# The first network in seven tiles of 2, 3, 3, 4, 4, 4 and 4 chunks instead of eight of 3

## The chip, the cores and the metric

One NeuronCore of one Trainium2 chip runs the whole program. The metric is device time in microseconds (us) of one execution. TensorE (PE) multiplies, VectorE (DVE) and ScalarE (ACT) do the elementwise work, GpSimd (POOL) one small operation per chunk, and SyncE (SP) issues nearly all DMAs.

## The reference

Three stages over 3072 tokens (4 sequences of 768) with 384 features, all in float32: a recurrence with 8 heads of 48, a gated network of 1536 hidden features after an RMS norm, and a second network of 2048.

```python
for t in range(S):                      # attention, per head
    state = f[:, :, t, :, None] * state + np.einsum('bhd,bhe->bhde', k[:, :, t], v[:, :, t])
    y[:, :, t] = np.einsum('bhd,bhde->bhe', q[:, :, t], state)

xn = x / rms * rms_g                    # first network
g = xn @ w_gate
silu = g * (1.0 / (1.0 + np.exp(-g)))
x = (silu * (xn @ w_val)) @ w_out

h = x @ w_in                            # second network
g = np.where(h >= 1, h, np.where(h <= -1, 0.0, (h + 1) ** 2 / 4))
return g @ w_out
```

## The kernel before

**Chunks and tiles.** The recurrence is computed in 24 chunks of 128 tokens (C), numbered 0 to 23, six to a sequence. The first network takes three chunks at a time, a tile of N = 384 tokens, so there are NT = 8 tiles. It goes through its 1536 hidden features in JB = 12 steps j. The second network works in six tiles of 512 tokens and 16 steps.

**A step of the first network.** Every product is made of three passes (high half by high half, low by high, high by low), since each float32 number is kept as two rounded parts, `high` and `low`. A step is `gate(i, j)` (9 matmuls into `gate_ps`), `value(i, j)` (9 into `val_ps`) and `project_out(i, j - 1)` (9 into `acc`), each matmul with a 128x128 weight and one column per token of the tile. ACT takes the sigmoid of the gate (`sigmoid_gate`), DVE multiplies (`use_gate`, `use_value`), ACT rounds (`round_h`) and DVE takes the rest (`rest_h`). `gate(i, j + 1)` needs `use_gate(i, j)`; `value(i, j + 1)` needs `use_value(i, j)`; `project_out(i, j)` needs both parts of h. There is one bank each for `gate_ps` and `val_ps`.

**Attention inside the tiles.** While PE works on tile i, the chunks of tile i + 1 are attended. The order is written by hand: a tile has 36 slots, three to a step (after `gate`, after `value`, after `project_out`), and each engine has a table that says what it does in which slot (`attention`; `second_tile` for the chunks worked on during the first tile). On PE a chunk is one block, `attend(n)`, with the scores of chunk n + 1 at its end, at slots 9, 18 and 26 (BLOCKS). Between `attend(n)` and `attend(n + 1)` this happens: ACT squares y of chunk n (`square_sum`), POOL makes the root, DVE normalises (`normalise`) and turns 32x32 blocks (`block_x`); SP then stores the blocks to memory (`store_x`), loads them back turned (`load_x`, four DMAs) and only then loads v of chunk n + 1 (`load_v`, two DMAs into the single buffers `v_sb` and `v_early`), all in order on one queue (`tile_moves`). `attend(n + 1)` waits for that v. ACT and DVE split the turned x into its parts (`round_x`, `rest_x`) for the next tile. k goes a like way (`block_kd`, `store_kd`, `load_kd`).

**Start.** Chunks 0, 1 and 2 are attended before the first matmul of the first network. Here PE turns x itself (`turn_x`), and `keep_warm` matmuls fill some of the gaps. The 12 weight blocks of 576 KB come through SP and are split on ACT and DVE (`split_wb`), 0 and 1 ahead of the first step, the others one per step of the first tile; in that tile PE also turns k (`turn_kd`) and x.

**End of the first network.** During the last tile ACT and DVE split the second network's weights (`split_wc`) as their space in `high` and `low` falls free, and x2 for its first tile of 512 tokens (`split_x2(0)`, in step 1). The outputs of each tile are copied out of `acc` by `copy_x2`.

## Time and profile before

| | |
|---|---|
| median of 3 runs | 940.39 us (940.36 to 940.61) |
| the profiled execution | 939.75 us |
| its span in the trace | 938.0 us |
| PE busy | 927.7 us, 99% of the span |
| DVE busy | 561.4 us, 60% |
| ACT busy | 333.3 us, 36% |
| first matmul of the first network | at 26.90 us |
| first matmul of the second network | at 541.00 us |

The span runs from the first to the last recorded instruction; the execution has 1.75 us outside it. The start times of consecutive groups of matmuls tell how far apart matmuls are issued (their pitch); the duration of one includes its way through the array and is longer. In a list in order of time, "x3" merges three instructions and gives the time from the first's start to the last's end. What stands in square brackets is the engine's idle time before the group, and what ended it.

### The profile page before, as it was taken

Reading aid. Unit: us, or ns where it says so; the run is one execution under the profiler, and the core shown is the slowest. Engines: PE = TensorE matmul, PEld = TensorE weight load, DVE = VectorE, ACT = ScalarE, POOL = GpSimd, SP = SyncE. Lnnn points to the kernel's source line nnn. Section 1 sums busy time; section 2 is a strip of 40 time slices with the busy share of each in tenths; the row PEclk is TensorE's granted clock in tenths of the full one; section 3 lists DMA queues with packets and bytes.
Section 4 is the critical chain, followed back from the end, with each engine's and each line's share of the span. In section 5 each row is a group of like instructions: output and inputs, shape, how many; then the busy total and the mean of one; then the engine's idle time right before and its main releaser. Section 6 shows DMA issues by size and latency. Waiting matters only on the chain.

```text
span 938.0 us, 19782 instructions
## 1 busy us (share of the span) xinstructions
PE 927.7 (99%) x7833; PEld 840.0 (90%) x7833; DVE 561.4 (60%) x1004; ACT 333.3 (36%) x586; POOL 15.0 (2%) x35
## 2 busy tenths in 40 slices
PE   7999999999999999999999999999999999999998
PEld 4899999999999999999999988888888888888886
DVE  8788666747657566666566565455455445555453
ACT  4543333223223223323234443333333333333433
POOL 1000000000000000000000000000000000000000
PEclk9999999999999999999999999999999999999999
DMA  6731342232333423332322300000000000000000
GB/s 238 262 120 54 111 123 86 81 106 90 93 96 94 131 67 111 103 95 81 115 101 89 97 1 1 1 34 0 0 34 0 34 0 0 34 0 0 34 1 35
DMA packets 50273, 64.43 MB, mean 69 GB/s; under 512 B 13888, under 2 KB 41152, under 8 KB 50240
## 3 DMA queue, kind: packets, MB, share of 16 engines
q1 hardware_dynamic: 50096, 63.84, 21.5%
q8 instruction: 24, 0.39, 0.2%
q10 hardware_dynamic: 144, 0.13, 0.0%
q14 instruction: 9, 0.07, 0.0%
HBM read 50.97 MB, written 12.98 MB: 68 GB/s over the span
## 4 chain that ended last, share of the span: by engine, by line
PE 96%; issue 3%; DVE 0%; POOL 0%; ACT 0%; POOLq 0%; DVEq 0%
PE gate_ps L567 16%; PE val_ps L567 16%; PE acc L643 14%; PE acc L589 11%; PE gate_ps L631 10%; PE val_ps L631 10%; PE acc L647 7%; PE acc L593 5%; PE pair_ps L441 2%; PE y_ps L482 2%; PE y_ps L498 2%; PE pair_ps L487 1%; PE acc L658 0%; DVE low L1142 0%; PE pair_ps L424 0%
## 5 line engine op out<-in xcount | busy, mean ns | idle before, releaser
L860 ACT ACTIVATE raw<-raw,columns 128x512 f32<-128x512 f32 x96 | 69.4, 723 | 155.2 <-DVE raw L1218 155.2
L643 PE MATMUL acc<-high 128*128 128x512 f32 x282 | 109.7, 389 | 0.0
L643 PE MATMUL acc<-high,low 128*128 128x512 f32 x282 | 109.7, 389 | 0.0
L799 ACT ACTIVATE act_buf<-gate_ps 128x384 f32<-128x384 f32 x96 | 47.2, 491 | 139.3 <-PE gate_ps L567 139.3
L589 PE MATMUL acc<-high,low 128*128 128x384 f32 x288 | 96.2, 334 | 0.0
L589 PE MATMUL acc<-high 128*128 128x384 f32 x288 | 96.2, 334 | 0.0
L804 ACT ACTIVATE high<-h_buf 128x384 fp32r<-128x384 f32 x96 | 50.5, 526 | 122.9 <-DVE h_buf L1156 122.9
L867 ACT ACTIVATE high<-qd 128x512 fp32r<-128x512 f32 x96 | 60.7, 632 | 73.1 <-DVE qd L1223 73.1
L1218 DVE TENSOR_SCALAR raw<-val_ps 128x512 f32<-128x512 f32 x48 | 33.2, 691 | 76.9 <-PE val_ps L631 76.9
L647 PE MATMUL acc<-low,high 128*128 128x512 f32 x282 | 79.2, 389 | 0.0
L1156 DVE TENSOR_TENSOR h_buf<-val_ps,h_buf 128x384 f32<-128x384 f32 x96 | 53.5, 557 | 38.5 <-PE val_ps L567 37.9
L1150 DVE TENSOR_TENSOR h_buf<-gate_ps,act_buf 128x384 f32<-128x384 f32 x96 | 52.5, 547 | 37.8 <-ACT act_buf L799 37.8
L1218 DVE TENSOR_SCALAR raw<-gate_ps 128x512 f32<-128x512 f32 x48 | 33.1, 689 | 61.9 <-PE gate_ps L631 61.7
L1166 DVE TENSOR_TENSOR low<-qd,high 128x512 fp32r<-128x512 f32 x96 | 65.7, 685 | 5.7 <-ACT high L867 5.1
L567 PE MATMUL gate_ps<-high 128*128 (+1 forms) x288 | 67.8, 343 | 0.8 <-issue 0.6
L567 PE MATMUL val_ps<-high 128*128 (+1 forms) x288 | 67.0, 340 | 0.0
L567 PE MATMUL val_ps<-high,low 128*128 (+1 forms) x288 | 65.6, 335 | 0.0
L567 PE MATMUL gate_ps<-high,low 128*128 (+1 forms) x288 | 65.5, 334 | 0.0
L567 PE MATMUL gate_ps<-low,high 128*128 (+1 forms) x288 | 65.4, 334 | 0.0
L593 PE MATMUL acc<-low,high 128*128 128x384 f32 x288 | 65.4, 334 | 0.0
L567 PE MATMUL val_ps<-low,high 128*128 (+1 forms) x288 | 65.4, 334 | 0.0
L643 PEld LDWEIGHTS acc<-high 128*128 128x128 f32 x282 | 52.9, 188 | 11.3
(139 smaller groups left out, 1778.2 us busy)
## 6 DMA issues: line engine op xcount, KB each, us to landing
raw<-qkf_dram SPq DMA_DIRECT2D x22, 770.0 KB, 4.5
x_all<-wb_dram SPq DMA_DIRECT2D x12, 576.0 KB, 4.5
kd_turn_dram<-after SPq DMA_DIRECT2D x18, 256.0 KB, 2.9
kd<-kd_turn_dram SPq DMA_DIRECT2D x72, 64.0 KB, 2.0
v_sb<-v_dram SPq DMA_DIRECT2D x22, 192.0 KB, 2.5
v_early<-v_dram SPq DMA_DIRECT2D x22, 192.0 KB, 2.5
out_dram<-x_all SPq DMA_DIRECT2D x5, 768.0 KB, 3.8
x_turn_dram<-x_all SPq DMA_DIRECT2D x18, 192.0 KB, 1.9
```

The source lines that it names most:

```text
L567: mm = pe.matmul(bank[:, 0:N], wb_part(w, j, part, k), x[:, par, k, :], start=(k == 0 and x is x_hi and w is w_hi), stop=(k == KM - 1 and ...
L589: pe.matmul(acc[:, m, 0:N], wb_part(w, j, 2, m), h_hi[:, j % 2, :], start=(j == 0 and w is w_hi), stop=False)
L593: mm = pe.matmul(acc[:, m, 0:N], wb_part(w_hi, j, 2, m), h_lo[:, j % 2, :], start=False, stop=(j == JB - 1))
L631: mm = pe.matmul(t[:, 0:N2], wc_part(w, j, 0, k), x[:, (i + 1) % 2, k, :], start=(k == 0 and x is x2_hi and w is w_hi), stop=(k == KM - 1 ...
L643: pe.matmul(acc[:, m, 0:N2], wc_part(w, j, 1, m), h2_hi[:, j % 2, :], start=(j == 0 and w is w_hi), stop=False)
L647: mm = pe.matmul(acc[:, m, 0:N2], wc_part(w_hi, j, 1, m), h2_lo[:, j % 2, :], start=False, stop=(j == JC - 1))
L860: nc.scalar.activation(act2_buf[:, j % 2, :], act2_buf[:, j % 2, :], ACT.Square, bias=half_col[:, :], scale=0.5).then_inc(square_ready, 1)
L867: nc.scalar.activation(h2_hi[:, j % 2, :], h2_buf[:, j % 2, :], ACT.Copy)\
L1150: nc.vector.tensor_tensor(h_buf[:, j % 2, :], gate_ps[:, 0:N], act_buf[:, :], ALU.mult)\
L1156: nc.vector.tensor_tensor(h_buf[:, j % 2, :], val_ps[:, 0:N], h_buf[:, j % 2, :], ALU.mult)\
L1166: nc.vector.tensor_tensor(h2_lo[:, j % 2, :], h2_buf[:, j % 2, :], h2_hi[:, j % 2, :].bitcast(F32), ALU.subtract).then_inc(g_lo_ready, 1)
L1218: nc.vector.tensor_scalar(act2_buf[:, j % 2, :], t[:, 0:N2], 1.0, -1.0, ALU.min, ALU.max)\
```

## The change

The first network is cut into seven tiles of 2, 3, 3, 4, 4, 4 and 4 chunks (SIZES), so of 256, 384, 384 and four times 512 tokens. The constants that were NT, CT and N become tables and the helpers `begin`, `width` and `half`. There are 7 times 12 steps of 27 matmuls in place of 8 times 12, and each matmul has 256, 384 or 512 columns.

- **x buffers.** The two buffers of x parts become a ring of 7 chunks. A tile of four takes chunks 0 to 3 or 3 to 6, so two tiles in a row share chunk 3; `round_x(i, 3)` therefore waits for the last `value` of tile i - 1. In the ring the columns of one tile lie in runs of 128. The host puts the chunks back in order (ORDER).
- **Attention.** Two chunks, not three, are attended ahead of the first network, three (2, 3, 4) during tile 0, three (5, 6, 7) during tile 1 by the new table `attention_3`, and four each during tiles 2 to 5 by `attention_4`. Tile 2 has 384 tokens and carries the four chunks of tile 3; tiles 3, 4 and 5 have 512 and are a loop. The blocks stand at slots 7, 14, 20 and 27 in `attention_4` and at 12, 20 and 27 in `attention_3`.
- **Chunk 5.** Its k and q are decayed in slots 0 to 4 of tile 1 rather than at the end of tile 0.
- **Start.** `split_wb(0)` moves ahead of `rest_x(0, 0)`, `turn_x(0)` ahead of the `keep_warm`. SP loads raw data of chunk 2 as soon as chunk 0 has given its buffer free.
- **Handover.** x2 of the second network's first 512 tokens is split in two pieces, three chunks in step 1 of the last tile and the fourth (`split_x2_last`) behind the last step's weight splits, since the space is the shared chunk's.
- **Small things.** `copy_x2` of a tile stands at that tile's end on ACT. `act_buf` is gone: the sigmoid is written to `h_buf`, whose second half lies in a part of the output array.

```diff
+SIZES = 2, 3, 3, 4, 4, 4, 4
+BEGIN = tuple(sum(SIZES[:i]) for i in range(len(SIZES) + 1))
+TILES = len(SIZES)
+LOOP = 3
+FIRST = SIZES[0]
+CARRIED = BEGIN[2]
+RING = 7
+ORDER = [BEGIN[i] + (c + 3 * ((i + 1) % 2) if k == 4 else c) % k for i, k in enumerate(SIZES) for c in range(k)]
+SC = S // C
...
+BLOCKS_3 = 12, 20, 27
+BLOCKS_4 = 7, 14, 20, 27
+STAGE, STAGES = 3, 5
...
+        x_hi, x_lo = (x[:, NX:NX + RING * DM].rearrange("p (c k t) -> p c k t", k=KM, t=C) for x in (high, low))
...
+        def begin(i):
+            return BEGIN[i] if isinstance(i, int) else (i - LOOP) * SIZES[LOOP] + BEGIN[LOOP]
+
+        def width(i):
+            return C * SIZES[i if isinstance(i, int) else LOOP]
+
+        def half(n, c):
+            return (n if isinstance(n, int) else c) % 2
+
+        def x_tile(x, i, k):
+
+            chunks, odd = width(i) // C, (i + 1) % 2
+            return x[:, bass.ds((RING - 4 if chunks == 4 else RING - 3) * odd, chunks), k, :]
+
+        def x_chunk(x, i, c):
+
+            return x[:, (i + 1) % 2 * (RING - 3) + c if c < 3 else c, :, :]
...
+                def tile_moves(n, chunks, last=False):
...
+                    for c in range(1, chunks):
+                        store_kd(n + c)
+                        sp.wait_ge(qd_ready, n + c + 1)
+                        load_raw(n + c + 1)
+                        load_kd(n + c)
+                        store_x(n + c - 1)
+                        load_x(n + c - 1)
+                        sp.wait_ge(y_made, n + c)
+                        load_v(n + c)
...
+                    attend(0, 0)
+                    turn_kd(1, acc[:, 1, :])
+                    score_alone(1, 1)
+                    turn_x(0, turned_x[0])
+                    keep_warm(WARM_SCORES)
+                    attend(1, 1)
+                    keep_warm(WARM_LAST)
+                    turn_x(1, turned_x[1])
...
+                def attention_4(i, slot):
+                    n = begin(i)
                     if slot == 1:
                         score_alone(n, 0)
-                    elif slot == BLOCKS[0]:
+                    elif slot == BLOCKS_4[0]:
                         attend(n, 0, scores_next=True)
-                    elif slot == BLOCKS[1]:
+                    elif slot == BLOCKS_4[1]:
                         attend(n + 1, 1, scores_next=True)
-                    elif slot == BLOCKS[2]:
-                        attend(n + 2, 2)
+                    elif slot == BLOCKS_4[2]:
+                        attend(n + 2, 2, scores_next=True)
+                    elif slot == BLOCKS_4[3]:
+                        attend(n + 3, 3)
...
+                    elif c == 3:
+                        act.wait_ge(val_made, i * JB)
...
+                def split_x2_last():
+
+                    act.wait_ge(val_made, TILES * JB)
+                    nc.scalar.activation(x2_hi[:, 1, RING - 4, :, :], x2_chunks[:, 0, RING - 4, :, :], ACT.Copy)\
+                        .then_inc(x2_hi_ready, 1)
...
+                    elif slot == 8:
+                        update_state(n)
+                    elif slot == 9:
+                        normalise(n)
+                        decay_state(n + 1, 1)
+                    elif slot == 10:
+                        decay_after(n + 2)
+                    elif slot == 11:
+                        block_x(n)
+                        decay_k(n + 2, 2)
+                        decay_upto(n + 2, 2)
+                        block_kd(n + 2)
+                    elif slot == 12:
+                        decay_q(n + 2, 2)
...
+                    elif slot == 16:
+                        normalise(n + 1)
+                        decay_state(n + 2, 2, 1 if isinstance(i, int) else (i - LOOP) % 2)
+                    elif slot == 17:
+                        block_x(n + 1)
+                        decay_after(n + 3)
...
+                    elif slot == 22:
+                        update_state(n + 2)
+                        decay_state(n + 3, 3)
+                    elif slot == 23:
+                        normalise(n + 2)
+                        block_x(n + 2)
+                    elif slot == 27:
+                        rest_x(i, 2)
...
+                decay_state(1, 1)
...
-                decay_k(2, 2, raw_first[2])
-                decay_upto(2, 2, raw_first[2])
+                split_wb(0)
+                rest_x(0, 0, turned_x[0])
                 update_state(1)
-                decay_q(2, 2, raw_first[2])
-                decay_state(0, 2)
+                decay_after(2)
                 normalise(1)
-                mask_scores(2)
-                rest_x(0, 0, val_ps)
-                split_wb(0)
-                update_state(2)
-                rest_x(0, 1, gate_ps)
-                normalise(2)
+                rest_x(0, 1, turned_x[1])
                 split_wb(1)
-                rest_x(0, 2, val_ps)
+                decay_k(2, 0)
                 gated_mlp(0, 1, split=True, attention=second_tile)
-                with dve.Fori(1, NT - 1) as i:
-                    gated_mlp(i, i + 1)
-                gated_mlp(NT - 1, None)
+                gated_mlp(1, 2, attention=attention_3)
+                gated_mlp(2, 3, attention=attention_4)
+                with dve.Fori(LOOP, TILES - 1) as i:
+                    gated_mlp(i, i + 1, attention=attention_4)
+                gated_mlp(TILES - 1, None)
```

**Order on DVE between two attention blocks.** In the loop of the kernel before, from the `mask_scores` (L1002) that follows the block at slot 9, whose next block is nine slots later. L1150, L1156 and L1161 are `use_gate`, `use_value` and `rest_h`, L983 is `block_x`.

```order
L1002 TENSOR_TENSOR scores<-pair_ps,causal 128x768
L1150 TENSOR_TENSOR h_buf<-gate_ps,act_buf 128x384
L1154 REGISTER_ALU
L1156 TENSOR_TENSOR h_buf<-val_ps,h_buf 128x384
L1009 TENSOR_TENSOR state<-pair_ps,decayed 128x192
L1015 SCALAR_TENSOR_TENSOR xs<-y_ps,columns,g_rows 128x384
L983 STREAM_TRANSPOSE x_all<-xs 128x3x4x32
```

The same place in the changed kernel, in tile 2, from the `mask_scores` (L1087) after the block at slot 7, whose next block is seven slots later. L1309, L1316 and L1323 are `use_gate`, `use_value` and `rest_h`, L1068 is `block_x`.

```order
L1087 TENSOR_TENSOR scores<-pair_ps,causal 128x768
L1309 TENSOR_TENSOR h_even<-gate_ps,h_even 128x384
L1316 TENSOR_TENSOR h_even<-val_ps,h_even 128x384
L1094 TENSOR_TENSOR state<-pair_ps,decayed 128x192
L1100 SCALAR_TENSOR_TENSOR xs<-y_ps,columns,g_rows 128x384
L1079 TENSOR_TENSOR decayed<-state,whole 128x192
L1323 TENSOR_TENSOR low<-h_even,high 128x384
L1018 SCALAR_TENSOR_TENSOR after<-raw,restart_words 128x515
L1309 TENSOR_TENSOR x_all<-gate_ps,x_all 128x384
L1316 TENSOR_TENSOR x_all<-val_ps,x_all 128x384
L1068 STREAM_TRANSPOSE x_all<-xs 128x3x4x32
```

`block_x` has moved behind the second `use_value` after the block, where it stood behind the first.

**Order on DVE at the end of the first network.** Before, from the last `use_gate` on; L1204 is `split_wc`, L1218 the second network's first operation.

```order
L1150 TENSOR_TENSOR h_buf<-gate_ps,act_buf 128x384
L1156 TENSOR_TENSOR h_buf<-val_ps,h_buf 128x384
L1204 TENSOR_TENSOR low<-qd,high 128x768
L1204 TENSOR_TENSOR low<-scores,high 128x768
L1161 TENSOR_TENSOR low<-h_buf,high 128x384
```

In the changed kernel; L1368 is `split_wc`, L1382 is `split_x2_last`.

```order
L1309 TENSOR_TENSOR x_all<-gate_ps,x_all 128x512
L1316 TENSOR_TENSOR x_all<-val_ps,x_all 128x512
L1368 TENSOR_TENSOR low<-qd,high 128x768
L1368 TENSOR_TENSOR low<-scores,high 128x768
L1382 TENSOR_TENSOR low<-x_all,high 128x384
L1323 TENSOR_TENSOR low<-x_all,high 128x512
```

The new split stands behind two weight splits and ahead of the last `rest_h`. `hidden(0, 0)`, the second network's first nine matmuls, waits for it; in the kernel before what it waits for was made in step 1.

## Rows read from the trace of the kernel before

**Rows 1.** The page, parts 1 and 2: PE busy; PE's granted clock in 40 slices.

```profile
PE 927.7 (99%) x7833; PEld 840.0 (90%) x7833; DVE 561.4 (60%) x1004; ACT 333.3 (36%) x586; POOL 15.0 (2%) x35
...
PEclk9999999999999999999999999999999999999999
```

**Rows 2.** Timeline of PE: start, us, engine, line; 18 matmuls of 384 columns between.

```profile
299.74 0.68 PE L567 MATMUL gate_ps<-high 128*128 x3
...
302.86 0.33 PE L589 MATMUL acc<-high 128*128 128x384 f32 x1
```

**Rows 3.** Chain of waits, second network: start, us, what; 18 matmuls of 512 between.

```profile
616.28 2.04 PE val_ps L631 x9
620.36 2.04 PE gate_ps L631 x9
```

**Rows 4.** Timeline of PE in the start: four matmuls of 128 columns.

```profile
12.60 0.65 PE L424 MATMUL acc<-ident,kd 128*128 128x128 f32 x4
```

**Rows 5.** Busy time by stretch: first tile (nearly all), then one loop tile.

```profile
26.90:84.03 57.13, 56.97 (x712) 54.46 (x712) 46.49 (x82) 28.45 (x49) 1.11 (x2) 1.00 0.46 159
...
275.19:340.33 65.14, 65.14 (x758) 63.55 (x757) 41.61 (x84) 19.58 (x43) 1.67 (x3) 1.00 0.32 97
```

**Rows 6.** Timeline of the start: second and third attention block, normalise, first gate matmul.

```profile
16.52 0.87 PE L482 MATMUL y_ps<-wide,qd 112*32 112x96 f32 x32 [0.32 <-DVE scores L1002]
...
20.45 1.12 PE L540 MATMUL acc<-causal,ident 128*128 128x512 f32 x2
21.41 0.49 PE L508 MATMUL gate_ps<-ident,xs 128*128 128x128 f32 x3
21.83 0.87 PE L482 MATMUL y_ps<-wide,qd 112*32 112x96 f32 x32
...
25.05 0.62 DVE L1015 SCALAR_TENSOR_TENSOR xs<-y_ps,columns,g_rows 128x384 f32<-128x384 f32 x1 [1.06 <-POOL columns L411]
...
26.90 0.41 PE L567 MATMUL gate_ps<-high 128*128 128x384 f32 x1 [0.63 <-issue]
```

**Rows 7.** Timeline of PE, DVE and SP's queue from one attention block to the next.

```profile
306.08 0.87 PE L482 MATMUL y_ps<-wide,qd 112*32 112x96 f32 x32
...
308.77 0.79 PE L567 MATMUL val_ps<-high 128*128 x3
...
310.73 0.56 DVE L1156 TENSOR_TENSOR h_buf<-val_ps,h_buf 128x384 f32<-128x384 f32 x1 [0.41 <-PE val_ps L567]
...
312.11 0.58 DVE L983 STREAM_TRANSPOSE x_all<-xs 128x384 f32<-128x384 f32 x1
...
312.78 0.36 SPq L293 DMA_DIRECT2D x_turn_dram<-x_all  x1
...
317.42 0.37 SPq L265 DMA_DIRECT2D v_early<-v_dram  x1
...
323.04 0.87 PE L482 MATMUL y_ps<-wide,qd 112*32 112x96 f32 x32
```

**Rows 8.** The tile `v_early`: time from its DMAs' issue to their landing.

```profile
DMA to landing us min/median/max: 2.4/2.5/5.9
```

**Rows 9.** SP's queue in the last, unrolled tile: store of x, second load of v.

```profile
443.05 0.36 SPq L293 DMA_DIRECT2D x_turn_dram<-x_all  x1
...
447.20 0.43 SPq L265 DMA_DIRECT2D v_early<-v_dram  x1
```

**Rows 10.** Groups of DVE by shape, whole run: busy, mean ns of one.

```profile
L1142 DVE TENSOR_TENSOR low<-x_all,high 128x1152 fp32r<-128x1152 f32 x12 | 16.2, 1350 | 0.2
L1150 DVE TENSOR_TENSOR h_buf<-gate_ps,act_buf 128x384 f32<-128x384 f32 x96 | 52.5, 547 | 37.8 <-ACT act_buf L799 37.8
L961 DVE TENSOR_TENSOR kd<-raw,after 128x256 f32<-128x256 f32 x23 | 9.6, 419 | 0.9 <-PE pair_ps L441 0.9
L1223 DVE TENSOR_TENSOR qd<-gate_ps,raw 128x512 f32<-128x512 f32 x48 | 33.2, 691 | 10.7 <-ACT raw L860 10.7
L1204 DVE TENSOR_TENSOR low<-qd,high 128x768 fp32r<-128x768 f32 x3 | 2.8, 949 | 0.0
```

More of the change, by code:

```diff
@@ L100, in build @@
         raw = sb("raw", [P, RW])
-        raw_first = [raw] + [staging[:, c * RW:(c + 1) * RW] for c in range(CT - 1)]
+        x2_chunks = x2_all[:, :, :].rearrange("p k (i c t) -> p i c k t", c=N2 // C, t=C)
+        unwritten = [staging[:, (k + 1) * T - N2:(k + 1) * T] for k in range(KM)]
+        h_buf = h_even, unwritten[0]
+        raw_second = staging[:, 0:RW]
         v_sb = sb("v_sb", [P, 2, NP, D])
@@ L131, in build @@
         ident = sb("ident", [P, P])
[L134 removed]
+        v_second = [staging[:, o:o + DM] for o in (RW, RW + DM)]
         act2_buf = raw[:, 0:2 * N2].rearrange("p (i n) -> p i n", i=2)
@@ L372, in _ @@
                 store_kd(CARRIED)
-                with sp.Fori(2, NT - 1) as i:
-                    tile_moves(i * CT)
-                tile_moves((NT - 1) * CT, last=True)
+                for i in range(2, LOOP + 1):
+                    tile_moves(begin(i), SIZES[i])
+                with sp.Fori(LOOP + 1, TILES - 1) as i:
+                    tile_moves(begin(i), SIZES[LOOP])
+                tile_moves(begin(TILES - 1), SIZES[-1], last=True)
                 stages = len(wc_stages)
@@ L819, in gated_mlp @@
                             attention(following, 3 * j)
-                        if j == 0 and not split:
-                            copy_x2(i - 1)
                         if j > 0:
@@ L1076, in attention, with attention_3 @@
-                def attention(i, slot):
-                    n = i * CT
-                    if slot == 1:
+                def attention_3(i, slot):
+                    n = begin(i)
+                    if slot == 0:
+                        decay_after(n)
+                    elif slot == 1:
+                        decay_k(n, 0)
+                    elif slot == 2:
+                        decay_upto(n, 0)
+                    elif slot == 3:
+                        decay_q(n, 0)
+                        block_kd(n)
+                    elif slot == 4:
+                        decay_state(n, 0)
+                    elif slot == 6:
+                        mask_scores(n)
+                    elif slot == 8:
```

558 lines of the change are left out of this document (311 added, 247 removed).

## Prediction

> **What bounds the kernel now.** I read the page first, then busy time by stretch, then the chain of waits and the timelines. [...] The loop tiles have no gap at all, 65.14 busy of 65.14 us, with DVE at 41.6 [rows 5]. So the time is the sum of what PE issues, plus the start. What the change can save is the fixed part of a matmul and exposed time in the start; what it can lose is a wait on PE where now there is none. The question is therefore how much cover each producer has today, and how much it keeps.
>
> **Matmul pitch.** 18 matmuls of 384 columns take 302.86 - 299.74 = 3.12 us, 173.3 ns each [rows 2]; 18 of 512 take 4.08 us, 226.7 ns [rows 3]. The difference of 53.4 ns for 128 columns is 0.417 ns a column, which leaves 13.3 ns that no column pays for. The columns of the first network stay the same in sum (24 chunks times 12 steps times 27 weights); the matmuls fall from 8 x 12 x 27 = 2592 to 7 x 324 = 2268. The saving is 324 x 13.3 ns = 4.3 us. Matmuls of 256 columns don't occur in the trace: by the line they have a pitch of 120 ns. Above, the nearest row is four of 128 columns in 0.65 us [rows 4]; with 0.27 us for the last one that is 127 ns each, so a load of weights could hold 256 columns to about 127 as well, 324 x 7 ns = 2.3 us dearer; below, no row excludes the 107 ns that the columns alone take, 4.3 us cheaper. I take the line, which two rows make and one of 128 columns hardly contradicts.
>
> [...]
>
> **Start.** Before, the third attention block starts at 21.83 and the first gate matmul at 26.90, 5.07 later, over y, the root, normalise at 25.05, the turn and the rounding [rows 6]. Now the second block is the last one. It began at 16.52, held by its scores' mask. DVE loses the 1.2 us scan of chunk 2 ahead of that mask but PE gets `turn_x(0)` and one keep-warm of 0.96 us (20.45 to 21.41) ahead of the block, so it starts at about 16.2. The same 5.07 behind it gives 21.3, so **-5.6 us**. Weight block 0 is no longer behind the raw data of chunk 2 and block 1 is issued some 3 us earlier, so their splits don't hold it. On the other side the chunk that leaves the start is attended inside the stream: 18 such chunks become 19. One costs (65.14 - 324 x 0.1733) / 3 = 3.0 us [rows 2, 5], so **+3.0 us**.
>
> **First tile.** PE's part falls to 324 x 0.120 = 38.9 us plus three chunks of 3.0 and their turns (21 matmuls of 128 columns, 2.6 us), 50.5 us. DVE now does 46.5 us in 57.1 [rows 5]. In the narrower tile it has ten weight splits of 1.35, 36 gate operations of 256 columns at 0.42 (the row with 256 columns) and some 17 us of attention (what the other terms leave of 46.5, and the rest of chunk 4) [rows 10]: 45.6 us, or 90%. This isn't even. Steps 4 and 5, and 7 and 8, hold two splits (2.7), six gate operations (2.5) and of a chunk everything from `decay_k` to the mask (5.6), 10.8 us, against 54 x 0.12 + 1.0 for scores + 0.9 for turns = 8.4 on PE. The slack from a gate's end to the next gate is 18 x 0.12 less sigmoid, latency and `use_gate`, 1.2 us. So each pair costs PE about 1.2, and step 0 half a microsecond where `use_gate` now stands behind a split and `decay_k(2)`: less what the even steps give back, **+2.2 us**, with 0 and 5 as bounds.
>
> **The v loads.** A block of attention ends at A = 308.77; DVE's `use_value` starts at A + 1.96, 0.27 behind the value's last matmul, `block_x` at A + 3.34, the store of x at +4.01 and the second load of v at +8.65 [rows 7]. It lands 2.5 later [rows 8], at A + 11.15. The next block starts at A + 14.27 [rows 7], so today 3.1 us cover it. From the start of `block_x` to v it is 7.8 us, and 7.3 where SP's code is unrolled (447.20 - 443.05 in place of 4.64) [rows 9].
> Now the blocks stand closer and `block_x` is further behind. In tile 2, which has 384 columns and four chunks and unrolled SP code, the first block is followed by 63 matmuls, 10.9 + 0.13 = 11.05 us, and `block_x` by the order stands behind the second `use_value`: 27 matmuls 4.81, +0.27, +0.47 = 5.55; v at 12.87. PE waits 1.8. Second block: 54 matmuls, 9.49; `block_x` at 3.99, v at 11.3; 1.8. Third: 11.05, with `normalise` ahead of `block_x`, v at 11.95; 0.9. The fourth has 16 slots. The second block of tile 1 (slots 20 to 27) is like the third, 0.9. In the 512-column tiles DVE's `use_value` takes 0.69 [rows 10]: first block, 63 x 0.2267 + 0.13 = 14.4 against 27 x 0.2267 + 0.13 + 0.27 + 0.60 + 7.81 = 14.9; second, 12.4 against 12.9; third, 14.4 against 13.5. So 0.5 twice in tiles 3 and 4, and nothing in tile 5, whose SP code is unrolled. Sum: tile 1 **+0.9**, tile 2 **+4.5**, tiles 3 and 4 **+2.1 us**. If the load takes 0.5 less or more, the seven waits are 3.4 less or more.
>
> **Shared chunk and handover.** `round_x(i, 3)` waits for the last value, and DVE's `rest_x` stands ahead of the last `use_gate`: 0.20 + 0.52 + 0.52 + 0.55 + 0.05 = 1.85 us to the next tile's gate. The nine matmuls that cover it take 1.56 in tile 2 (**+0.3**) and 2.04 in the others, where `use_gate` takes 0.69: 1.99, covered by a hair. At the end of the last tile DVE does `use_value` (0.27 + 0.60), two weight splits (2 x 0.87, their pitch), then the new split (0.55): 3.2 us against 2.04 on PE: **+1.1 us**. These three operations' durations are in [rows 10]. The other moves (chunk 5's decay, `copy_x2`) lie in steps with more slack than they take, and cost nothing while DVE is at 72% or less in those tiles.
>
> **Sum.** -5.6 - 4.3 + 3.0 + 2.2 + 0.9 + 4.5 + 2.1 + 0.3 + 1.1 = **+4.2 us**. The profiled execution's 939.75 becomes 943.9, the median 940.39 becomes 944.6.
>
> **Rivals.**
> 1. *The cover holds.* DVE and v come in time everywhere, as now where PE never waits in a loop tile [rows 5]. Then only -5.6 - 4.3 + 3.0 = -6.9 is left: 933.5 us. For it speaks that all cover is 3 us or more today; against it that the 7.3 us from `block_x` to v are four DMA trips on one queue and can't shrink with the tile. It decides by the gap between blocks in tile 2: faster if these waits are under 1 us in sum. Chance 0.13.
> 2. *Only the 384-column tiles wait.* Their 5.7 us and the handover's 1.1 stay, the others fall below what I can resolve: -6.9 + 6.8, 940.3 us. Chance 0.22.
> 3. *DVE bounds the first tile and falls behind in tile 2 as well*, where it has 48.9 us in about 68 and four chunks' bursts: another 2 to 6 us, 948.5. Chance 0.11.
> 4. *Runs of 128 cost.* The x operand now lies in runs of 128 columns for 7 x 12 x 18 + 864 = 2376 matmuls. No row shows such an operand at this width. Each ns would be 2.4 us; at 5 ns the time is 956. Chance 0.04.
> [...]
>
> **How the numbers follow.** The forecast itself, all waits within a factor of one and a half, has the other 0.49, and its own range is 941.5 to 948. The range for 8 in 10 leaves out rivals 1, 4 and 5 and the outer end of 3: 937.5 to 949.5. A change of 0.2%, 1.9 us, is about what a measurement of this kernel can tell from none. Faster is rival 1, rival 5 and a quarter of rival 2, 0.20; same is most of the rest of rival 2 and the forecast's low end, 0.22; slower 0.58.
>
> **What would show it.** The first gate matmul at 21.3 us; 256-column matmuls 120 ns apart; PE waiting at the attention blocks of tile 2 for `v_sb` or `v_early`, 1.8, 1.8 and 0.9 us, and 0.5 at two blocks in tiles 3 and 4; a wait of 1.1 ahead of the second network for `low`; PE idle of about 2 us in steps 4 to 8 of the first tile. PE's busy share would fall from 99% by about 1 point. The prediction is wrong if v lands well under 7 us after `block_x` starts, if DVE's bursts in the first tile reach PE much more or not at all, or if the pitch at 256 columns isn't near 120.

## The result, and the profile after

The changed kernel takes 963.07 us (median of 4, 960.5 to 964.0) against 940.38: a ratio of 1.0234, 95% interval 1.0222 to 1.0246. Slower was right, the size was not: +22.7 us where +4.2 was forecast, 13.6 above the top of the range. The profiled execution took 962.73 with a span of 961.0, 23.0 more than before.

The page of the changed kernel, parts 1 to 4 (busy time, granted clock, DMA queues, chain):

```profile
PE 930.0 (97%) x7500; PEld 788.0 (82%) x7500; DVE 555.9 (58%) x971; ACT 329.2 (34%) x561; POOL 15.4 (2%) x35
...
PEclk9999999999999999999999999999999999999999
...
q8 instruction: 55, 0.90, 0.4%
...
PE 91%; issue 4%; DMA 3%; SPq 1%; DVE 1%; POOL 0%; ACT 0%; DVEq 0%; POOLq 0%; ACTq 0%
```

PE is now at 97% where it was at 99% [rows 1]. The chain of waits has one stranger: DMA, which the prediction expected. Its "issue", in which PE waits for nothing that the profile shows, is 4%. The other stranger is in the queues: 55 packets of instructions, 0.90 MB, so 16 KB each. The page of before has less than half of them, and 3% of "issue", so "issue" alone hardly tells the two kernels apart:

```profile
q8 instruction: 24, 0.39, 0.2%
...
PE 96%; issue 3%; DVE 0%; POOL 0%; ACT 0%; POOLq 0%; DVEq 0%
```

The timeline of PE of the changed kernel, first network (start, us, line, tile, in brackets the idle time before it and what ended it), shows where its idle time is:

```profile
21.93 0.36 PE L597 MATMUL gate_ps<-high 128*128 128x256 f32 x1 [0.63 <-issue]
...
25.78 0.59 PE L597 MATMUL gate_ps<-high 128*128 128x256 f32 x3 [1.46 <-DVE h_even L1309]
...
115.07 0.62 PE L597 MATMUL gate_ps<-low,high 128*128 128x384 f32 x2 [1.55 <-issue]
...
126.09 0.87 PE L500 MATMUL y_ps<-wide,qd 112*32 112x96 f32 x32 [1.04 <-issue]
...
160.75 0.79 PE L597 MATMUL gate_ps<-low,high 128*128 128x384 f32 x3 [0.89 <-issue]
...
171.33 0.87 PE L500 MATMUL y_ps<-wide,qd 112*32 112x96 f32 x32 [1.99 <-issue]
...
185.57 0.87 PE L500 MATMUL y_ps<-wide,qd 112*32 112x96 f32 x32 [1.90 <-issue]
...
190.81 0.92 PE L459 MATMUL pair_ps<-qd,kd 64*64 64x64 f32 x12 [2.65 <-issue]
...
219.87 0.47 PE L597 MATMUL gate_ps<-high 128*128 128x512 f32 x1 [0.26 <-DVE x_all L1309]
...
254.84 0.87 PE L500 MATMUL y_ps<-wide,qd 112*32 112x96 f32 x32 [0.48 <-DMA v_early<-v_dram]
...
313.32 1.38 PE L597 MATMUL val_ps<-high 128*128 x3 [2.29 <-issue]
...
404.38 0.94 PE L597 MATMUL val_ps<-high 128*128 x3 [2.28 <-issue]
...
563.58 0.47 PE L661 MATMUL gate_ps<-high 128*128 128x512 f32 x1 [1.11 <-DVE low L1382]
```

Three kinds stand here. The rows at L500 are the forecast waits for v at the head of an attention block; with those left out above they are 1.04 in tile 1, 1.99, 1.90 and 1.05 in tile 2, and 0.29 to 0.92 twice in each of tiles 3 to 5, 9.4 us. In tiles 1 and 2 the profile puts them down to "issue"; that they are waits for v is read from when v lands (the third load of `v_early` in tile 2 is issued at 202.2 and takes 2.6, PE goes on at 205.03) and from the first run below, in which they are gone. The rows at 115, 160 and 190 sit inside a run of matmuls, where the code has no wait at all. Those at 313 and 404 are the first matmul behind the jump back of PE's loop over tiles 3 to 5. These five are 9.7 us, and before has none of them.

Busy time of PE by stretches of 2 us in the same kernel (us, PE busy, granted clock, DMA share, GB/s):

```profile
190.00:192.00 2.00, 1.19 (x13) 0.68 0.02 5
192.00:194.00 2.00, 2.00 (x7) 0.50 0.03 8
194.00:196.00 2.00, 2.00 (x12) 0.97 0.00 0
312.00:314.00 2.00, 0.68 (x2) 0.90 0.12 31
314.00:316.00 2.00, 2.00 (x6) 0.50 0.19 46
316.00:318.00 2.00, 2.00 (x35) 0.75 0.21 62
```

Behind three of the gaps (190, 313, 404) the granted clock falls from 1.00 to 0.50 of full speed for 3.4 us. Page and mean clock (0.995) hardly show it. A fall costs 1.6 to 1.7 us, 4.9 in all: tile 4, for one, lasts 91.06 us from its first value matmul to the next tile's; 1.10 of that is waits for v and 2.28 the gap at the jump, which leaves 87.68. The same tile takes 86.01 in the run with the value load first, less its gap, where no fall stands behind the jump.

### The profile page after: what moved, and what is told of

It is laid out like the page before. It is cut to its first block, busy times and chain, and to the rows that moved or that the text cites. A ratio compares the mean times of both kernels' runs of the same rounds, so it can differ in the third digit from the quotient of the medians.

```text
span 961.0 us, 18720 instructions
## 1 busy us (share of the span) xinstructions
PE 930.0 (97%) x7500; PEld 788.0 (82%) x7500; DVE 555.9 (58%) x971; ACT 329.2 (34%) x561; POOL 15.4 (2%) x35
## 4 chain that ended last, share of the span: by engine, by line
PE 91%; issue 4%; DMA 3%; SPq 1%; DVE 1%; POOL 0%; ACT 0%; DVEq 0%; POOLq 0%; ACTq 0%
PE gate_ps L597 15%; PE val_ps L597 15%; PE acc L673 13%; PE gate_ps L661 10%; PE val_ps L661 10%; PE acc L619 9%; PE acc L677 7%; PE acc L623 4%; PE pair_ps L459 2%; PE y_ps L500 2%; PE y_ps L516 2%; DMA v_early<-v_dram 1%; DMA x_turn_dram<-x_all 1%; SPq L322 1%; PE pair_ps L505 1%
## 5 line engine op out<-in xcount | busy, mean ns | idle before, releaser
L619 PE MATMUL acc<-high 128*128 128x512 f32 (+2 forms) x252 | 90.0, 361 | 0.0
L619 PE MATMUL acc<-high,low 128*128 128x512 f32 (+2 forms) x252 | 89.3, 358 | 0.0
L597 PE MATMUL gate_ps<-high 128*128 (+3 forms) x252 | 66.7, 373 | 2.4 <-DVE h_even L1309 1.5
L597 PE MATMUL val_ps<-high 128*128 (+3 forms) x252 | 64.4, 364 | 4.6 <-issue 4.6
L597 PE MATMUL gate_ps<-low,high 128*128 (+3 forms) x252 | 63.7, 360 | 2.4 <-issue 2.4
L597 PE MATMUL val_ps<-low,high 128*128 (+3 forms) x252 | 64.3, 364 | 0.0
L597 PE MATMUL val_ps<-high,low 128*128 (+3 forms) x252 | 63.9, 362 | 0.0
L597 PE MATMUL gate_ps<-high,low 128*128 (+3 forms) x252 | 63.7, 361 | 0.0
L623 PE MATMUL acc<-low,high 128*128 128x512 f32 (+2 forms) x252 | 63.1, 358 | 0.0
L677 PEld LDWEIGHTS acc<-low,high 128*128 128x128 f32 x282 | 52.9, 188 | 11.0
```

Of the source, the lines that this page charges most:

```text
L597: mm = pe.matmul(bank[:, 0:width(i)], wb_part(w, j, part, k), x_tile(x, i, k), start=(k == 0 and x is x_hi and w is w_hi), stop=(k == KM - ...
L619: pe.matmul(acc[:, m, 0:width(i)], wb_part(w, j, 2, m), h_hi[:, j % 2, 0:width(i)], start=(j == 0 and w is w_hi), stop=False)
L623: mm = pe.matmul(acc[:, m, 0:width(i)], wb_part(w_hi, j, 2, m), h_lo[:, j % 2, 0:width(i)], start=False, stop=(j == JB - 1))
L677: mm = pe.matmul(acc[:, m, 0:N2], wc_part(w_hi, j, 1, m), h2_lo[:, j % 2, :], start=False, stop=(j == JC - 1))
```

## Experiments

Two questions: are the gaps and falls a follow-up of the v waits or a thing of their own, and if so, of what? The instruction packets point to PE's code. In the stretch from 160 to 480 us, where the loop over tiles runs, the DMA queues of before and then of the changed kernel are:

```profile
q1 hardware_dynamic: 33409, 30.32, 31.5%
```

```profile
q8 instruction: 31, 0.51, 0.7%
```

Before has no instruction queue there at all; the changed kernel loads 31 instruction packets. From one jump back to the next (308.8 to 399.7 us) these are nine packets:

```profile
q8 instruction: 9, 0.15, 0.7%
```

PE's branch instruction at the loop's end shows the same. Its three executions are the two jumps back and the way out. First the kernel before (six executions), then the changed one:

```profile
L681 PEldq COMPARE_BRANCH  x6: 76/208/238, 160.3 to 485.9; - x6
```

```profile
L713 PEldq COMPARE_BRANCH  x3: 76/4172/4179, 308.7 to 490.6; - x3
```

(Least, median and greatest duration in ns.) A jump back takes 0.21 us before and 4.2 us after. PE sees 2.3 of the 4.2, since the jump is reached at 308.7 while matmuls issued ahead of it run until 311.04.

### The value load first

```diff
                         load_kd(n + c)
-                        store_x(n + c - 1)
-                        load_x(n + c - 1)
                         sp.wait_ge(y_made, n + c)
                         load_v(n + c)
+                        store_x(n + c - 1)
+                        load_x(n + c - 1)
```

> The changed kernel with one thing moved: SyncE issues the value load of a chunk (v_sb, v_early) ahead of the move of xs (store_x, load_x) and no longer behind it. Theory A (two separate causes): the waits of the update and score-value matmuls for v_sb and v_early, 9.4 us in sum in the changed kernel (1.0 in tile 1, 5.0 in tile 2, 0.5 to 0.9 at two chunks of each later tile), go, and what takes the rest of the loss (gaps of 2.3 us at each jump back of the tile loop, gaps of 1 to 2.7 us in straight code, and about 2 us at half clock behind them) stays: 953 to 955 against 963.1. Theory B (the gaps and the clock falls are a follow-up of the v waits, PE arriving late at the loop's end with its buffers full): the gaps at the jumps and the falls go as well, 936 to 942. Theory C: SyncE's queue is not what holds v back; the waits stay or move to the tensors that are now behind it, 960 to 965.

The run took 945.51 us (944.4 to 947.4), ratio 1.0052 [1.0036, 1.0069]: between A and B, so neither is right as it stands. All v waits are gone. The gap at 190 shrank to 0.60, and those in the straight code of tiles 1 and 2 (1.52, 0.86) and at both jumps stayed:

```profile
301.44 0.93 PE L597 MATMUL val_ps<-high 128*128 x3 [2.35 <-issue]
...
389.73 0.94 PE L597 MATMUL val_ps<-high 128*128 x3 [2.28 <-issue]
```

But the clock does not fall behind them:

```profile
298.00:300.00 2.00, 1.09 (x5) 1.00 0.21 57
300.00:302.00 2.00, 0.56 (x3) 1.00 0.10 27
302.00:304.00 2.00, 2.00 (x23) 1.00 0.27 73
```

So the order on SyncE's queue is worth 17.6 us by the medians. Of the 17.1 between the profiled executions 9.4 are waits, 2.1 the gap at 190, 4.9 half clock, and 0.7 a start and a first tile that were shorter in this one. The jump gaps are a cause of their own. One of the four executions, the slowest with 947.42, had a mean granted clock of 0.996 where the others had 1.0, so a fall can come without the waits too.

### Size of the loop body

Theory F, a guess from the changed kernel's trace: a body beyond some size has its instructions loaded again in each pass (nine packets from jump to jump there), and PE stands at each jump back (2.29 and 2.28 us there). With about 2 us for a fall of the clock behind each gap, an estimate from the same trace, that is 4.3 us a jump, 21.5 for the five jumps in the kernel before; with 940.4 and the 15.7 us of added work that is 977.6 for the block twice. Rival R takes register arithmetic for the cause and not the length. The test is the kernel before, with the score block of every chunk in PE's loop computed two or three times:

```diff
-                    for a in range(NP // 2):
+                    for a in list(range(NP // 2)) * (1 if isinstance(n, int) else 2):
```

(with 3 for the second run.)

> The kernel before, with the score block of every chunk inside PE's loop of tiles computed twice (same result): 18 more blocks of 32 matmuls, 0.87 us each, 15.7 us of pure work. The loop body grows from 757 matmuls to 853; the changed kernel's has 896. [...] Rival R (register arithmetic of the run-time operand addresses that the change brought, nothing to do with size): 956.1 and no gap, whatever the size.

> The same with the score block three times: 31.3 us of pure work, a loop body of 949 matmuls, more than the 896 of the changed kernel. Theory F: gaps of about 2.3 us at 5 jumps and clock falls behind them, instruction packets all through the loop, 940.4 + 31.3 + 21.5 = 993. Rival R (register arithmetic): 971.7, no gaps, no instruction packets between 160 and 480 us.

They took 972.48 us (977.6 forecast) and 987.03 (993). An added block cost 0.66 us, not 0.87 (tile 65.13 us before, 66.44 with two blocks more, in the run further down), so the pure work is 11.8 and 23.6 us. The rest, some 20, is what Theory F put at 21.5. Timeline of PE with the block twice:

```profile
166.82 0.79 PE L567 MATMUL val_ps<-high 128*128 x3 [2.45 <-issue]
...
236.59 1.04 PE L567 MATMUL val_ps<-high 128*128 x3 [2.39 <-issue]
...
307.97 0.78 PE L567 MATMUL val_ps<-high 128*128 x3 [2.44 <-issue]
...
379.17 0.79 PE L567 MATMUL val_ps<-high 128*128 x3 [2.28 <-issue]
...
450.46 0.78 PE L567 MATMUL val_ps<-high 128*128 x3 [2.37 <-issue]
```

Five jumps, five gaps, 42 instruction packets in the loop's stretch, nine from each jump to the next, and a fall of the clock behind four. With the block three times there are five such gaps as well, a fall behind two, and six gaps of 0.22 to 0.52 us inside the tripled block. No v wait, no change of the tiling: the kernel before can be made to do it by nothing but a longer body.

### Straight code

PE's `Fori` over tiles replaced by a Python loop, in before, in after, and in after with the value load first:

```diff
-                with pe.Fori(LOOP, TILES - 1) as i:
+                for i in range(LOOP, TILES - 1):
```

In the kernel before, a wait on `kdT_ready`, which a chunk with a run-time number doesn't have, is also kept off the chunks that are now written out.

> The kernel before with PE's loop over tiles 1 to 6 written out straight, so that no jump back and no run-time operand address is left on PE in the first network; the work is the same. Theory F: instruction packets go on to 480 us, no gap of 2.3 us at the tiles' ends, but gaps where the data queues keep the DMA engines full: 941 to 950. Rival R (registers and jumps cost, straight code is free): 938 to 940.6, no gaps.

> The changed kernel with PE's loop over tiles 3 to 5 written out straight: no jump back left in the first network; the value loads stay behind the move of xs. Theory F (a loop body beyond some size is fetched again at each jump back and PE stands 2.3 us there; straight code is fetched ahead): the gaps of 2.29 and 2.28 us at tiles 4 and 5 go, and with them the two falls of the clock behind them (about 2 us each), since no run has shown a fall there without such a gap: 963.1 - 8.6 = 954.5, 952 to 957. The gaps in straight code of tiles 1 and 2 (1.55, 0.89, 2.65 us) stay. Theory G (straight code costs as well, where v loads and moves keep the DMA engines busy): new gaps of 0.5 to 2.6 us in tiles 4 and 5 take their place, 957 to 965.

> The changed kernel with both edits: PE's loop over tiles 3 to 5 written out straight, and the value load issued ahead of the move of xs. The two gaps at the jumps that the run with the value load first still shows (2.35 and 2.28 us) go: 945.5 - 4.6 = 940.9, 939.5 to 942. Theory G (gaps in straight code take their place): 943 to 946. The straight-code gaps of tiles 1 and 2 (1.5, 0.9, 0.6) stay in both.

Before, straight: 940.54, ratio 1.0001 [0.9991, 1.0010], 30 instruction packets from 160 to 480 us and not one gap. Only PE's code was written out here, so the packets on this queue are PE's. Loading code ahead cost nothing there; Theory F's 941 to 950 was too dear. After, straight: 957.28, at the foot of Theory G's range and 0.3 above the top of Theory F's; the gaps at the jumps and the falls behind them are gone, but PE's clock now falls at 171 and 188 (the second time for about twice as long), beside waits of 2.26 and 2.03 for v, and one new gap of 0.96 came in tile 5. Straight with the value load first: 940.64, ratio 1.0003 [0.9994, 1.0013], as forecast (940.9). Its tiles 3 and 4 take 85.6 us each with nothing waiting.

### Size or place

The next two kernels contradict a limit on size. First, fewer matmuls in after (with the value load first):

```diff
                     for p in range(NP):
-                        for s in range(C // QW):
-                            q = slice(s * QW, (s + 1) * QW)
-                            pe.matmul(y_heads[q, :, p, :], qd[0:PR, half(n, c), p, q],
+                        pe.matmul(y_heads[:, :, p, :], qd[0:PR, half(n, c), p, :],
...
```

> The changed kernel with the value load first, and the four query slices of each product of the state (y_heads from wide) computed by one matmul of 128 stationary columns in place of four of 32: PE's loop body falls from 896 matmuls to 800 (757 fit in the kernel before, 853 didn't), and a block of 32 matmul records that takes 0.87 us becomes one of 8. Such a block then costs between 0.22 us (27 ns each, as now) and 0.87 (four times as long each), 19 chunks. Theory F with the limit above 800: no gap at the two jumps, 945.5 - 4.6 = 940.9 and from 0 to 12 less for the shorter block, so 929 to 941. Limit below 800: gaps of 2.3 us stay, 933 to 945.5.

Then before with the block twice in two of three chunks:

```diff
-                    for a in range(NP // 2):
+                    for a in list(range(NP // 2)) * (2 if not isinstance(n, int) and c in (1, 2) else 1):
```

> The kernel before with the score block computed twice for the chunks 1 and 2 of each tile of PE's loop and once for chunk 0: a body of 821 matmuls, 12 more blocks of 0.87 us, 10.4 us of pure work. It narrows where Theory F's limit lies (757 within, 853 beyond). Within: 940.7 + 10.4 = 951.1 and no gap at the jumps. Beyond: five gaps of 2.4 us and falls of the clock behind some, 963 to 967.

The first, 954.89, is above both forecasts and worse than without the edit: each jump costs two gaps (2.17 + 1.83, 2.41 + 1.60) and the clock falls behind both, for about twice as long as in the changed kernel. The second, 948.47, has no gap and no instruction packet in the loop, though its body is the larger. The traces give the length of a body as PE's records from one jump to the next. In the first run these are 804 matmuls, as many weight loads, 15 waits, 41 register operations and the branch, 1,665 in all; in the second 820, 820, 12, 35 and 1, so 1,688. A matmul of the code stands there as two records, one in f32 as four: the 16 that make a product of the state are 32 matmuls and 32 weight loads in the trace of the changed kernel. (Where the expectations count 757, 853 and 896 matmuls in a body, the traces have 756, 852 and 900.)

What differs is where the body begins. Theory P counts blocks of 256 instructions. In straight code the traces have 257 records of PE from one packet of 16 KB to the next in the kernel before (7,448 over 29 packets, 160 to 480 us), and 254 in the changed one written out, both with its own order of loads and with the value load first (6,605 over 26, 6,848 over 27). Where a block begins no trace shows: the places past a multiple of 256, 252 and 93 for these two bodies, are the author's estimate from the kernel's code. That made Theory P, and a test that changes nothing but the place:

```diff
                 def first_attention():
+                    for _ in range(140):
+                        pe.wait_ge(consts_ready, 7)
```

(120 of them in the first run. Two of these waits make one instruction: the traces have 60 and 70 more.)

> The run with the small body (value load first, four query slices in one matmul, 954.9 us) with 60 more wait instructions on PE at its very start, where PE stands for its first data; each is on a semaphore long passed, so they do nothing. Counted in PE's instructions (two for a matmul, four for one in f32, one for a wait or a register operation), its loop body has 1,665 and began at number 5,116, which is 252 past a multiple of 256; it now begins 56 past one. Where instruction packets were loaded they were of 16 KB, and straight code took 6.2 of them for a body of 1,560 instructions, so a packet holds about 256. Theory P (PE keeps 7 such blocks; what counts is how many blocks the body touches, its size and its place): before 1,560 from 93 on touches 7 and is kept; 1,688 from 93 on touches 7 and was kept; 1,752 from 93 on touches 8 and was reloaded; 1,665 from 252 on touches 8 and was reloaded; 1,665 from 56 on touches 7 and is kept. So the gaps at both jumps (2.2 + 1.8 and 2.4 + 1.6) and the two falls of the clock behind them go: 939 to 943, and no instruction packets inside the loop. Theory R (the register operands of this loop's x slices, or its size above 1,660 with them, force the reload wherever it lies): 954 to 956, gaps as before.

> The kernel before with the score block twice for chunks 1 and 2 in PE's loop (948.5 us, no gap at the jumps, no instruction packets in the loop), with 70 more wait instructions on PE at its very start: the same body of 1,688 instructions now begins 163 past a multiple of 256 and no longer 93. Theory P: it now touches 8 blocks in place of 7, so it is reloaded in each pass: about 8 or 9 packets a tile, five gaps of 2.3 us at the jumps and falls of the clock behind some: 960 to 967. Any theory in which size alone or the kind of instruction decides: 948 to 949.5, no gap.

In the gaps and the packets both came out as Theory P says; in time both lie above their ranges (939 to 943, 960 to 967), because the waits at the start weren't free. The small body, moved by 60 instructions, has no gap at the jumps and 6 packets in the stretch from 210 to 480 us where it had 25, all 6 in the first pass. It takes 945.29 us, of which the waits at the start cost 4.5 (first gate matmul at 26.80 for 22.33), so 940.8 without them. The 1,688 instructions, moved by 70, went from 948.5 to 973.47. Of these 25 us (26.4 between the profiled executions), 8.2 lie in the start (35.91 for 27.68, where a gap of 1.82 and a fall of the clock come on top of the waits), 12.4 are these gaps, and most of the rest is half clock behind three of them:

```profile
175.07 1.32 PE L569 MATMUL val_ps<-high 128*128 x3 [2.46 <-issue]
...
245.74 0.78 PE L569 MATMUL val_ps<-high 128*128 x3 [2.50 <-issue]
...
316.40 0.79 PE L569 MATMUL val_ps<-high 128*128 x3 [2.46 <-issue]
...
385.64 0.78 PE L569 MATMUL val_ps<-high 128*128 x3 [2.52 <-issue]
...
456.31 0.79 PE L569 MATMUL val_ps<-high 128*128 x3 [2.45 <-issue]
```

The DMA queues of that run, 160 to 480 us, beside none of the kind in the run without the shift:

```profile
q8 instruction: 42, 0.69, 0.9%
```

The waits also move the loop in time, by 4.5 and 8.2 us. The last run of this series moves it neither in place nor, by more than 0.8 us, in time (first value matmul of tile 3 at 213.90, for 213.15 with the value load first). Only the loop is made to fit:

```diff
                     for p in range(NP):
-                        for s in range(C // QW):
-                            q = slice(s * QW, (s + 1) * QW)
+                        width_q = C if not isinstance(n, int) and c < 3 else QW
+                        for s in range(C // width_q):
+                            q = slice(s * width_q, (s + 1) * width_q)
```

> The changed kernel with the value load first, and the four query slices of a product of the state in one matmul only for chunks 0 to 2 of the tiles in PE's loop: the body falls from 1,857 instructions to 1,713 and begins, as in the changed kernel, 60 past a multiple of 256; the straight code ahead of it is untouched. Theory P: 60 + 1,713 is within 7 blocks of 256, so it is kept: the gaps of 2.35 and 2.28 us go, 9 merged blocks cost 0.16 us each (1.03 against 0.87): 945.5 - 4.6 + 1.4 = 942.3, with the straight-code gaps of tiles 1 and 2 (3.0 us) as they were. Theory R: both gaps stay and may be doubled, as in the run with the small body, 946 to 955.

It took 942.07 us (forecast 942.3). Both gaps are gone, and a jump takes 0.2 us again:

```profile
L714 PEldq COMPARE_BRANCH  x3: 76/213/230, 298.1 to 470.7; - x3
```

The tiles of the loop take 86.3 us against 85.6 in straight code. Step by step, 0.57 of that is the three merged blocks (a step with one takes 9.25 for 9.06 us, so 0.19 each where their own rows say 0.16), and some 0.2 stands in the last step, where the jump is.

All eleven loops stand in one table:

| kernel | begins past a multiple of 256 | instructions | blocks touched | gaps at the jumps | us |
|---|---|---|---|---|---|
| before | 93 | 1,560 | 7 | none | 940.4 |
| score block in part | 93 | 1,688 | 7 | none | 948.5 |
| the same, 70 further | 163 | 1,688 | 8 | 5 | 973.5 |
| score block twice | 93 | 1,752 | 8 | 5 | 972.5 |
| score block thrice | 93 | 1,944 | 8 | 5 | 987.0 |
| after | 60 | 1,857 | 8 | 2 | 963.1 |
| after, v first | 60 | 1,857 | 8 | 2 | 945.5 |
| small body | 252 | 1,665 | 8 | 2, doubled | 954.9 |
| the same, 60 further | 56 | 1,665 | 7 | none | 945.3 |
| merged in the loop | 60 | 1,713 | 7 | none | 942.1 |
| all mended (below) | 76 | 1,665 | 7 | none | 938.8 |

In every reloaded loop of the table, nine packets are loaded from one jump to the next; in the others none. The lengths are those of the traces. The places, and with them the blocks touched, are the author's estimate: the count starts at the program's first instruction of PE, and that the blocks start there too isn't known. The traces record 2,548 instructions of PE ahead of the loop in the kernel before and 5,603 in the changed one, 105 and 89 fewer than this count. The table holds for any offset from 52 less to 3 more, or, by the traces' own numbers, if a block begins 53 to 92 instructions ahead of the first one recorded. So one number is fitted to eleven loops; what needs no fit is that the same body, moved by 60 or by 70, changed sides.

### All three mended

The value load first; wide matmuls in the loop and for chunks 4, 5, 6, 8 and 9; and at VectorE's last step:

```diff
                             for jc in wc_due(j):
                                 split_wc(jc)
+                                if j == JB - 1 and jc == wc_due(j)[0]:
+                                    split_x2_last()
-                    if following is None:
-                        split_x2_last()
                     rest_h(i, JB - 1)
```

> The changed kernel with what the runs so far point to, three edits at places that don't touch each other. First, the value load ahead of the move of xs. Second, four query slices in one matmul in PE's loop of tiles and for chunks 4, 5, 6, 8 and 9 of the straight code: the loop body has 1,665 instructions and begins 76 past a multiple of 256, so by Theory P it touches 7 blocks and is kept (no gap at the jumps, no packets in the loop), and the straight code is 240 instructions shorter ahead of the three gaps at 115, 160 and 184 us. Third, VectorE takes the rest of the shared chunk's split (low from x_all, 128x384) ahead of the last weight split but one at the end of the first network and not behind it, 0.9 us earlier, where PE waits 1.11 us for it. Theory P with straight code bound by the number of instructions to be fetched: the 3.2 us of gaps in tiles 1 and 2 shrink to 0 to 1, 17 merged blocks cost 0.16 us each (8 more than the 9 of the run before, 1.3), the handover's wait falls from 1.11 to 0.2: 942.1 - 2.7 + 1.3 - 0.9 = 939.8, 938.5 to 941. If the straight-code gaps don't come from the number of instructions, they stay: 942 to 943. The kernel before stands at 940.2 to 940.7.

It took 938.78 us (938.3 to 939.5), ratio to before 0.9981 [0.9972, 0.9990]: 0.2% faster than the kernel before and 2.5% faster than the changed one, within the range forecast. The trace has 1,665 records of PE in a pass of the loop, no instruction packet from one jump to the next, and jumps back of 0.25 and 0.21 us with no gap behind them. The waits of PE, with those of 0.3 us and less left out:

```profile
PE acc L573 <- DMA raw<-qkf_dram: 3.7, 1, 3.7
PE pair_ps L459 <- DVE qd L1057: 1.0, 2, 0.6
PE gate_ps L598 <- issue: 0.6, 1, 0.6
PE gate_ps L598 <- DVE h_even L1310: 0.6, 1, 0.6
```

The gaps of the straight code at 115, 160 and 184 are gone as well, as they were in both runs with the small body and not where only the loop was touched (1.51, 1.18 and 0.48). The handover's wait is 0.2.

The packets tie the straight-code gaps to the loading of instructions by time. In the changed kernel single instruction packets of 16 KB start at 112.58, 158.20 and 188.43 us and take 1.0 to 1.1 us, and PE goes on at 115.07, 160.75 and 190.81, 1.4 to 1.5 us after each has landed. With the value load first, and with the loop alone merged, all six gaps end in the same way, 1.2 to 1.5 us after a packet.

## Why the prediction was wrong

Its list of costs was nearly right; one step failed, and no rival names what came in its place. It is the sentence "so the time is the sum of what PE issues, plus the start", with the claim that a wait on PE comes from a producer. The sum put the supply of PE's own instructions at nothing, though the instruction packets are on the page, and the tiles of four chunks put 1,857 instructions into a loop that had 1,560. The runs showed 9.7 us of gaps that stand at the jumps of a reloaded loop (4.6) or end 1.4 to 1.5 us after an instruction packet (5.1), and the sum took for every tile the pitches of a trace with the clock at 1.00, where 4.9 us went to half clock.

- **Start, -5.6:** first gate matmul at 21.93, 5.0 earlier. Right within 0.6.
- **Pitch:** matmuls of 256 columns stand 120 ns apart; tiles 3 and 4 take 85.6 us where nothing waits, 85.4 by the prediction's figures. The fixed part of 13.3 ns holds, and rival 4 (dear runs of 128) is out. The chances also count a rival 5, whose larger saving per matmul no run shows; the runs showed these 13.3 ns. Tile 2, with the value load first, takes 71.32, so 69.9 less its gaps of 0.86 and 0.60, for 69.0 by the same figures.
- **First tile, +2.2:** 52.5 us from its first value matmul to the next tile's, for 52.7 forecast (50.5 + 2.2). The mechanism was wrong: one wait of 1.46 for `use_gate` in step 1 and none in steps 4 to 8. Rival 3 is out.
- **v loads, +7.5:** 9.4. Tile 1 1.04 (0.9), tile 2 1.99, 1.90, 1.05 (1.8, 1.8, 0.9), tiles 3 and 4 2.5 (2.1). Tile 5, held to be free because SyncE's code is unrolled there, 0.9. Rivals 1 and 2 are out. (What the prediction calls seven waits are eight in its own sum, which makes half a microsecond more or less of the load worth some 4 us and not 3.4.)
- **Shared chunk, handover:** 0.26 (0.3) and 1.11 (1.1).
- **Not in the sum:** gaps of 9.7: 4.6 at two jumps, where nine packets are loaded in a pass and which go when the body is merged or written out; 5.1 in the straight code, of which 2.1 went with the v waits and the rest with fewer instructions. And 4.9 of half clock.

So 4.2 + 9.7 + 4.9 + 1.9 (v) + 0.6 (start) + 0.9 (tile 2) + 0.4 (tile 1, 65.5 of work for 65.1) - 0.2 (first tile) = 22.4 of the 23.0 us. Each of the three loop tiles also holds 0.3 to 0.4 more than its straight form, 1 us in all; so the account closes within half a microsecond, and no better. The v waits were priced at what PE stands and nothing for what follows. Putting the load first gave back 17.6, nearly twice their 9.4.

The missing step, as the runs show it: PE's instructions are loaded in packets of 16 KB, 254 to 257 records of PE from one packet to the next in straight code. A loop that by the estimate lies in 7 blocks of 256 ran with no instruction packet from jump to jump (in the kernel before, none from 160 to 480 us); one that lies in 8 loaded nine packets a pass, and each jump back took 4.0 to 4.3 us, of which PE saw 2.2 to 2.5, in the small body with a second gap of 1.6 or 1.8. The kept and the reloaded loops of the table come apart in blocks of 256 and, wherever the first block is put, in those of no other power of two from 32 to 1,024.

What stays open: whether a body in 8 blocks is dropped because only 7 can be held or because the eighth is being filled ahead, the runs don't tell; that nine packets are loaded in a pass, one more than the body touches, fits the second. Nor why the clock fell behind one gap and not behind another like it: with the value load first both jumps have gaps of 2.3 us and no fall, with the v waits in the tile both have one, and executions of one kernel differ in it. Nor is it shown that the gaps in straight code come from full DMA engines. What is shown is that each ends after a packet, and that merging matmuls takes them away, in three kernels in which the code lies at different places; that it is the number of instructions and not their kind is argued. For the full engines the busy time of PE just ahead of the gap at 113.5 speaks, with a DMA share of 1.06 and 0.85 (columns as above):

```profile
111.00:112.00 1.00, 1.00 (x48) 1.00 1.06 437
112.00:113.00 1.00, 1.00 (x9) 1.00 0.85 257
113.00:114.00 1.00, 0.52 (x3) 1.00 0.27 70
```

## What to carry to other kernels

In these eleven loops, those that by the estimate lie in 7 blocks of 256 instructions of PE had no instruction packet from jump to jump and no gap; those in 8 had nine packets a pass and stood 2.2 to 2.5 us at each jump. So before making a loop's body longer, count its instructions on PE (the only engine tested here) and the blocks that it touches, and look at whether the profile has instruction packets inside the loop: the kernel before had none with 1,560 instructions, the changed one nine a pass with 1,857. Where a bigger tile is wanted, three ways took away the gaps at the jumps here: to merge small matmuls (945.5 to 942.1 us), to move the body's place (954.9 to 945.3, or 940.8 without the waits that moved it), or to write the loop out straight (945.5 to 940.6). A wait on PE can have a second price, the clock behind it: the value load moved ahead in its queue gave back 17.6 us, 9.4 of them waits and 4.9 half clock. The branch's own duration, 0.2 us in the kept loops and 4.0 to 4.3 in the reloaded ones, was the quickest sign here.

## What was not expected of the hardware

- 70 wait instructions that never wait, put some 95 us ahead of a loop, made it 12.4 us slower in gaps and more in half clock: nine packets were loaded in each pass where none had been, by the estimate because the body then lay in 8 blocks of 256 instructions and not in 7.
- The loading of instructions cost nothing in the kernel before written out straight: 30 packets of 16 KB in 320 us, no gap, 940.54 us for 940.4.
- Four f32 matmuls of 32 stationary columns and 96 moving ones, at four places of the columns, take hardly less than one of 128: 32 records in 0.87 us, 8 records in 1.03. The merge saves 48 instructions a block and costs 0.19 us a step.
- Waits that never wait aren't free: 60 instructions of them stand between 2.6 and 9.0 us, 0.11 us apart, and moved the first gate matmul by 4.5 us; the rest fell where PE stood for its first data anyway.
